# Reordering VectorE's and ScalarE's work inside a step of a pipelined attention stage

## The chip, the cores and the metric

The kernel runs on one core of one Trainium2 chip. The metric is the device time in microseconds (us); lower is better. Three runs of the kernel before gave 711.03 us as the median, from 709.82 to 712.80.

## The reference, cut to what matters

Three layers follow one another: causal attention with a cumulative bias, a mixture of experts with one expert per token, and a dense mixture over four experts. The change is in the first.

```python
# q, k, v: (2, 8, 576, 64) float32, s: (2, 8, 576)
scores = scale * np.matmul(q, k.transpose(0, 1, 3, 2))
cum = np.cumsum(np.maximum(s, 0.0), axis=-1)
bias = -(cum[:, :, :, None] - cum[:, :, None, :])
scores = np.where(causal, -1000000000.0, scores + np.minimum(bias, 0.0))
scores = scores - np.max(scores, axis=-1, keepdims=True)
attn = np.exp(scores)
attn = attn / (np.sum(attn, axis=-1, keepdims=True) + 1e-09)
x = np.matmul(attn, v)                      # then: x = moe(x), out = moe2(x)
```

## The kernel before

**Tiling.** The sixteen heads are worked in eight pairs; `hh` is 0 or 1 within a pair. The 576 rows of a head are cut into five row tiles, `ROWS = [64, 128, 128, 128, 128]`, which see `KEYS = [64, 192, 320, 448, 576]` keys because of the causal mask. One step is one row tile of both heads of a pair, so the attention stage has 40 steps, five to a pair. I call them step 0 to step 4 of a pair, by the row tile whose scores are made in it. Steps 0 and 1 have small score tiles, steps 3 and 4 large ones.

**Pipeline.** The work of a row tile is spread over four steps. With n the step now running, each engine executes, in the order in which it is written down:

- TensorE (`step`, L1345): the scores of tile n (L1292, and the mask, L1297) for both heads, the transposes of the probabilities of tile n-1 (`turn_probs`, L1324), the turning of the output of tile n-3 (`turn_out`, L1307), and probabilities times values of tile n-2 (`values`, L1340).
- VectorE (`step`, L951): the two maxima of tile n (`maximum`, L938: one instruction adds bias and scores and reduces, a short one reads the accumulator), with the guarded sums of tile n-2 (L957: row sums plus 1e-9, a tile of R x 2) between the two; then the copy of the second head's transposed probabilities of tile n-1 out of PSUM (`copy_probs`, L949), the reciprocal of the guarded sums (L966), and `normalise` of tile n-3 (L921, L925).
- ScalarE (`step`, L706): `gather_out` of tile n-3 (L686), `copy_probs` of the first head for tile n-1 (L695), the two exponentials of tile n (L702).
- GpSimd: a loop of its own. For each score tile it writes `bias = cum_bc - cum_col` (L557) into one of four buffers, as soon as the exponential four tiles earlier has released it. Behind the last four bias tiles of each pair (two of step 3, two of step 4) stands a quarter of a weight split (L540).

The scores of step n+1 overwrite the PSUM tiles of step n, so TensorE waits for both maxima of step n before it starts them (L1286, a wait on `max_ready`).

**Preparing the next pair.** q and k of the next pair are split in two parts, high and low. ScalarE makes the highs (`q_high` L669 in step 1, `k_high` L673 in step 2), VectorE the lows (`q_low` L900 in step 2, `k_low` L906 in step 3). The next pair's step 0 needs all four. SyncE's queue loads q and k of a later pair once the lows have been taken from the same buffers (`load_qk`, L362 and L363, a wait on `qk_lo`). In steps 0 and 1 ScalarE also makes half of a weight high each (L737), which GpSimd's splits need.

Of the kernel before, what the change touches and what calls it, by code (L numbers as in the profile page):

```python
# [16 lines left out]
NT = 5  # L17
# [39 lines left out]
PAIR_UNITS = UNITS // 2  # L57
# [5 lines left out]
def moe_chain_kernel(nc, q, k, v, s, wg, w1, w2, dp, u1, u2, out):  # L63
# [4 lines left out]
    with ExitStack() as ctx:  # L68
# [230 lines left out]
        def alone(eng):  # L299


            eng.sem_inc(m["passed"], 1)

        def unit(u):

            u %= PAIR_UNITS
            return u // NT, u % NT

        def next_pair(it, n):

            if n >= PAIR_UNITS or (isinstance(it, int) and it == ITERATIONS - 1 and n // NT == 1):
                return None
            return it * 2 + (n // NT + 1), 1 - n // NT
# [11 lines left out]
        def age(it, n, lag):  # L325

            u = n - lag
            if isinstance(it, int) and it == 0 and u < 0:
                return None
            return u if u < PAIR_UNITS else None  # L330
# [7 lines left out]
        def score_view(hh, R, K):  # L338

            if K > 512:  # L340
                return wide[hh][0:R, :].rearrange("p (a k) -> p a k", a=2)[:, :, 0:SPLIT]
            return wide[hh][0:R, 0:K]

        def key_view(t, R, K):

            return t[0:R, 0:K].rearrange("p (a k) -> p a k", a=2) if K > 512 else t[0:R, 0:K]
# [303 lines left out]
        def _(act):  # L650
# [12 lines left out]
            def q_high(pair, pl):  # L663

                own = (pair - pl) * 16
                act.wait_ge(qk_loaded[pl], own + 32)
                if not isinstance(pair, int):
                    alone(act)
                sc.activation(qT[pl][0][:, :], q_raw[pl][:, :], ACT.Copy, scale=SCALE).then_inc(m["qk_hi"], 1)  # L669

            def k_high(pl):

                sc.activation(kT[pl][0][:, :], k_raw[pl][:, :], ACT.Copy).then_inc(m["qk_hi"], 1)  # L673
# [8 lines left out]
            def gather_out(it, u):  # L682

                R = ROWS[unit(u)[1]]
                act.wait_ge(m["values_ready"], it * PAIR_UNITS + (u + 1))
                sc.activation(oT[u % 2][:, 0:R], bank[2 + u % 2][:, 0:R], ACT.Copy).then_inc(m["oT_ready"], 1)  # L686

            def copy_probs(it, u):

                i = unit(u)[1]  # L690
                n = min(i + 1, 4) * ROWS[i]
                act.wait_ge(m["turned_act"], it * PAIR_UNITS + (u + 1))
                if i == 4:
                    sc.activation(pT[0][u % 2][:, n:n + P], half[1][:, 0:P], ACT.Copy)
                sc.activation(pT[0][u % 2][:, 0:n], bank[0][:, 0:n], ACT.Copy).then_inc(m["pT_act"], 1)  # L695

            def exponents(it, u, hh):

                i, n = unit(u)[1], 2 * u + hh
                R, K, b = ROWS[i], KEYS[i], n % BIASES  # L700
                act.wait_ge(m["max_ready"], it * UNITS + (n + 1))
                sc.activation(probs[hh][i][0:R, 0:K], bias[b][0:R, 0:K], ACT.Exp, scale=-1.0,  # L702
                              bias=neg_max[b][0:R, :],
                              accum_out=sums[0:R, bass.ds(it * UNITS + n, 1)]).then_inc(m["exp_done"], 1)

            def step(it, n):  # L706
                turn_u, out_u = age(it, n, 1), age(it, n, 3)
                if out_u is not None:
                    gather_out(it, out_u)
                if turn_u is not None:  # L710
                    copy_probs(it, turn_u)
                if n < PAIR_UNITS:
                    exponents(it, n, 0)
                    exponents(it, n, 1)
                following = next_pair(it, n)
                if following is not None and n % NT == 1:
                    q_high(*following)
                if following is not None and n % NT == 2:
                    k_high(following[1])
                if n < PAIR_UNITS:  # L720
                    split_first(it, n)
# [155 lines left out]
        def _(dve):  # L877
# [19 lines left out]
            def q_low(pair, pl):  # L897

                dve.wait_ge(m["qk_hi"], pair * 2 + 1)
                ve.scalar_tensor_tensor(out=qT[pl][1][:, :], in0=q_raw[pl][:, :], scalar=SCALE, in1=qT[pl][0][:, :].bitcast(F32),  # L900
                                        op0=ALU.mult, op1=ALU.subtract).then_inc(m["qk_lo"], 1)
# [12 lines left out]
            def normalise(it, u):  # L914

                (pl, i), own = unit(u), it if u >= 0 else it - 1
                R = ROWS[i]
                dve.wait_ge(m["out_turned"], it * PAIR_UNITS + (u + 1))
                dve.wait_ge(m["inv_ready"], it * PAIR_UNITS + (u + 1))
                col = (own // 2) * (NT * XROW) + (own % 2) * (4 * D) + (i * XROW + pl * 2 * D)  # L920
                ve.tensor_tensor(x_flat[0:R, bass.ds(col, 2 * D)].rearrange("p (h d) -> p h d", h=2),  # L921
                                 bank[2 + u % 2][0:R, 0:P].rearrange("p (h d) -> p h d", h=2),
                                 inv[u % 2][0:R, :].unsqueeze(2).to_broadcast([R, 2, D]), ALU.mult)
                col = (own // 2) * (NT * LOGITS) + (own % 2) * (4 * E1) + (i * LOGITS + pl * 2 * E1)
                ve.tensor_tensor(logits_flat[0:R, bass.ds(col, 2 * E1)].rearrange("p (h e) -> p h e", h=2),  # L925
                                 bank[2 + u % 2][0:R, P:OUTW].rearrange("p (h e) -> p h e", h=2),
                                 inv[u % 2][0:R, :].unsqueeze(2).to_broadcast([R, 2, E1]),
                                 ALU.mult).then_inc(m["norm_done"], 1)

            def maximum(it, u, hh):  # L930

                i, n = unit(u)[1], 2 * u + hh
                R, K, b = ROWS[i], KEYS[i], n % BIASES
                dve.wait_ge(m["scores_ready"], it * UNITS + (n + 1))
                dve.wait_ge(m["bias_ready"], it * UNITS + (n + 1))
                alone(dve)
                scored = key_view(bias[b], R, K)
                ve.tensor_tensor_reduce(out=scored, in0=score_view(hh, R, K), in1=scored, scale=-1.0, scalar=3.0e38,  # L938
                                        op0=ALU.add, op1=ALU.min,
                                        accum_out=neg_max[b][0:R, :]).then_inc(m["max_ready"], 1)  # L940

            def copy_probs(it, u):

                i = unit(u)[1]
                n = min(i + 1, 4) * ROWS[i]
                dve.wait_ge(m["turned_dve"], it * PAIR_UNITS + (u + 1))
                if i == 4:
                    ve.tensor_copy(pT[1][u % 2][:, n:n + P], half[3][:, 0:P])
                ve.tensor_copy(pT[1][u % 2][:, 0:n], bank[1][:, 0:n]).then_inc(m["pT_dve"], 1)  # L949

            def step(it, n):  # L951
                turn_u, sum_u, out_u = age(it, n, 1), age(it, n, 2), age(it, n, 3)
                if n < PAIR_UNITS:
                    maximum(it, n, 0)
                if sum_u is not None:
                    R, own = ROWS[unit(sum_u)[1]], it if sum_u >= 0 else it - 1
                    ve.tensor_scalar(sums_eps[sum_u % 2][0:R, :],  # L957
                                     sums[0:R, bass.ds(own * UNITS + 2 * (sum_u % PAIR_UNITS), 2)], TINY, None,
                                     ALU.add).then_inc(m["sums_eps_ready"], 1)
                if n < PAIR_UNITS:  # L960
                    maximum(it, n, 1)
                if turn_u is not None:
                    copy_probs(it, turn_u)
                if sum_u is not None:
                    dve.wait_ge(m["sums_eps_ready"], it * PAIR_UNITS + (sum_u + 1))
                    ve.reciprocal(inv[sum_u % 2][0:R, :], sums_eps[sum_u % 2][0:R, :]).then_inc(m["inv_ready"], 1)  # L966
                if out_u is not None:
                    normalise(it, out_u)
                following = next_pair(it, n)
                if following is not None and n % NT == 2:  # L970
                    q_low(*following)
                if following is not None and n % NT == 3:
                    k_low(*following)
                if n == PAIR_UNITS:
                    partial_logits()
# [590 lines left out]
```

## Time and profile before

| | value |
|---|---|
| median of three runs | 711.03 us (709.82 to 712.80) |
| the profiled execution's own time | 707.46 us |
| its span | 705.6 us |
| mean granted TensorE clock | 0.984 |
| busy: TensorE 94%, VectorE 67%, ScalarE 43%, GpSimd 42% of the span | |
| the attention stage, first scores to last | 15.2 to 132.3 us |

"Busy" is the time in which an engine executes instructions. A row of the timeline gives the start, the duration, engine, line, operation, the tiles written and read, shapes and count; the brackets behind it give the idle time ahead of it and what ended that. "issue" there is time in which the engine waited for nothing that the profile shows. The kernel waits for a semaphore ahead of the scores with an instruction of its own, so the wait for the maxima shows mostly as issue ahead of L1292.

### The profile page before, as it was taken

Reading aid. Unit: us, or ns where it says so; the run is one execution under the profiler, and the core shown is the slowest. Engines: PE = TensorE matmul, PEld = TensorE weight load, DVE = VectorE, ACT = ScalarE, POOL = GpSimd, SP = SyncE. Lnnn points to the kernel's source line nnn. Section 1 sums busy time; section 2 is a strip of 40 time slices with the busy share of each in tenths; the row PEclk is TensorE's granted clock in tenths of the full one; section 3 lists DMA queues with packets and bytes.
Section 4 is the critical chain, followed back from the end, with each engine's and each line's share of the span. In section 5 each row is a group of like instructions: output and inputs, shape, how many; then the busy total and the mean of one; then the engine's idle time right before and its main releaser. Section 6 shows DMA issues by size and latency. Waiting matters only on the chain.

```text
span 705.6 us, 12710 instructions
## 1 busy us (share of the span) xinstructions
PE 665.1 (94%) x4576; PEld 599.6 (85%) x4577; DVE 469.9 (67%) x1099; ACT 304.7 (43%) x708; POOL 294.3 (42%) x279
## 2 busy tenths in 40 slices
PE   5988999779999999989699999999999999999996
PEld 5766777569999999989498899889988998899885
DVE  3688887647888888766765666466646654665463
ACT  2777777407777777524231333132313331332120
POOL 4777767353222222133605532553255225522514
PEclk9899999989999999999899999999999999999999
DMA  6524516238777777510001100110011001100003
GB/s 213 218 94 160 179 52 200 98 118 272 242 248 229 243 236 247 189 60 31 30 1 60 60 31 31 60 60 30 31 60 61 31 31 60 60 30 1 1 0 135
DMA packets 30089, 73.97 MB, mean 105 GB/s; under 512 B 5584, under 2 KB 5584, under 8 KB 30032
## 3 DMA queue, kind: packets, MB, share of 16 engines
q1 hardware_dynamic: 28128, 66.84, 28.3%
q0 software_dynamic: 1584, 5.15, 2.0%
q10 hardware_dynamic: 320, 1.22, 0.4%
q8 instruction: 36, 0.59, 0.4%
q14 instruction: 21, 0.17, 0.1%
HBM read 65.64 MB, written 7.55 MB: 104 GB/s over the span
## 4 chain that ended last, share of the span: by engine, by line
PE 87%; DVE 5%; issue 3%; POOL 2%; ACT 1%; DMA 1%; SPq 0%; DVEq 0%; POOLq 0%; ACTq 0%
PE wide L1525 27%; PE bank L1495 16%; PE bank L1403 6%; PE wide L1495 6%; PE wide L1417 6%; PE bank L1340 4%; PE wide L1292 3%; PE bank L1324 3%; PE bank L1405 3%; PE wide L1419 3%; PE bank L1307 2%; PE bank L1480 1%; PE bank L1267 1%; PE wide L1297 1%; DMA stages<-in_moe_w 1%
## 5 line engine op out<-in xcount | busy, mean ns | idle before, releaser
L1244 DVE SCALAR_TENSOR_TENSOR acc<-wide,p,acc 128x512 f32<-128x512 f32 x135 | 101.4, 751 | 72.6 <-PE wide L1525 72.6
L557 POOL TENSOR_TENSOR bias<-cum_bc,cum_col 64x64 f32<-64x64 f32 (+4 forms) x80 | 58.3, 738 | 32.1 <-ACT probs L702 27.0
L629 POOL TENSOR_TENSOR wr1l<-stages,wr1h 128x1024 fp32r<-128x1024 f32 x8 | 19.2, 2399 | 106.1 <-ACT wr1h L779 106.1
L1525 PE MATMUL wide<-wr0h,hT0h 128*128 128x512 f32 x144 | 57.6, 400 | 6.1 <-DVE acc L1242 6.1
L629 POOL TENSOR_TENSOR wr0l<-stages,wr0h 128x1024 fp32r<-128x1024 f32 x7 | 16.8, 2399 | 102.5 <-ACT wr0h L779 102.5
L938 DVE CUSTOM_DVE_ANT_0 bias<-wide,bias 64x64 f32<-64x64 f32 (+4 forms) x80 | 38.6, 484 | 29.7 <-PE wide L1297 20.1
L1525 PE MATMUL wide<-wr0h,hT0l 128*128 128x512 f32 x144 | 57.2, 397 | 0.0
L1525 PE MATMUL wide<-wr0l,hT0h 128*128 128x512 f32 x144 | 57.1, 396 | 0.0
L1525 PE MATMUL wide<-wr1h,hT1h 128*128 128x512 f32 x144 | 56.2, 390 | 0.0
L1525 PE MATMUL wide<-wr1h,hT1l 128*128 128x512 f32 x144 | 56.2, 390 | 0.0
L1525 PE MATMUL wide<-wr1l,hT1h 128*128 128x512 f32 x144 | 56.1, 389 | 0.0
L702 ACT ACTIVATE probs<-bias,neg_max 64x64 f32<-64x64 f32 (+4 forms) x80 | 44.6, 559 | 14.0 <-DVE neg_max L938 12.2
L854 ACT ACTIVATE spare<-bank 128x288 f32<-128x288 f32 x28 | 11.5, 411 | 76.7 <-PE bank L1495 76.7
L582 POOL TENSOR_TENSOR w_odd<-stages,w_odd 128x1024 fp32r<-128x1024 f32 x8 | 19.2, 2396 | 54.0 <-ACT w_odd L757 54.0
L1403 PE MATMUL bank<-xT,w_even 128*128 128x384 f32 x128 | 38.0, 360 | 1.3 <-DVE xT L1062 1.3
L1417 PE MATMUL wide<-h1T,w_even 128*128 128x384 f32 x128 | 38.6, 362 | 0.2 <-DVE h1T L1085 0.2
L1525 PEld LDWEIGHTS wide<-wr0h,hT0h 128*128 128x128 f32 x144 | 27.7, 192 | 12.5 <-DVE acc L1242 7.0
L1417 PE MATMUL wide<-h1T,w_odd 128*128 128x384 f32 x128 | 38.3, 361 | 0.0
L1403 PE MATMUL bank<-xT,w_odd 128*128 128x384 f32 x128 | 37.9, 360 | 0.0
L1069 DVE TENSOR_TENSOR w_odd<-stages,w_odd 128x1024 fp32r<-128x1024 f32 x24 | 31.3, 1303 | 8.1 <-ACT w_odd L757 8.1
L1340 PE MATMUL bank<-pT,v_nat 128*64 128x128 f32 (+1 forms) x480 | 34.5, 279 | 0.0
L757 ACT ACTIVATE w_odd<-stages 128x1024 fp32r<-128x1024 f32 x32 | 34.0, 1062 | 1.1 <-DMA stages<-in_moe_w 1.1
(296 smaller groups left out, 2151.1 us busy)
## 6 DMA issues: line engine op xcount, KB each, us to landing
stages<-in_moe_w SPq DMA_DIRECT2D x96, 512.0 KB, 4.2
cum_bc<-cum_dram SPq DMA_DIRECT2D x6, 576.0 KB, 7.7
x_rows<-x_slots SPq DMA_DIRECT2D x7, 384.0 KB, 4.5
v_nat<-in_v SPq DMA_DIRECT2D x8, 320.0 KB, 3.0
q_raw<-in_q SPq DMA_DIRECT2D x8, 288.0 KB, 3.0
k_raw<-in_k SPq DMA_DIRECT2D x8, 288.0 KB, 3.4
cum_bc<-cum_dram ACTq DMA_DIRECT2D x2, 576.0 KB, 4.7
x_dram<-x_nat SPq DMA_DIRECT2D x1, 1024.0 KB, 5.7
```

Of the source, the lines that this page charges most:

```text
L557: g.tensor_tensor(bias[u % BIASES][0:R, 0:K], cum_bc[0:R, bass.ds((4 * odd + 2 * pl + hh) * S, K)], cum_col[0:R, i, bass.ds(it * 4 + (2 * ...
L629: g.tensor_tensor(wr[r % 2][1][:, W2AT:ROUND_W], stage[slot], wr[r % 2][0][:, W2AT:ROUND_W].bitcast(F32), ALU.subtract).then_inc(m["w2_lo" ...
L702: sc.activation(probs[hh][i][0:R, 0:K], bias[b][0:R, 0:K], ACT.Exp, scale=-1.0, bias=neg_max[b][0:R, :], accum_out=sums[0:R, bass.ds(it * ...
L757: sc.activation(w_hi[par][:, u * PIECE:(u + 1) * PIECE], stage[u % 4][:, :], ACT.Copy).then_inc(m["hi_done"], 1)
L938: ve.tensor_tensor_reduce(out=scored, in0=score_view(hh, R, K), in1=scored, scale=-1.0, scalar=3.0e38, op0=ALU.add, op1=ALU.min, accum_out ...
L1069: ve.tensor_tensor(w_lo[par][:, c], stage[u % 4][:, :], w_hi[par][:, c].bitcast(F32), ALU.subtract).then_inc(lo_done[u % 4], 1)
L1244: ins = ve.scalar_tensor_tensor(out=acc[:, t, :], in0=y, scalar=p_, in1=acc[:, t, :], op0=ALU.mult, op1=ALU.add)
L1340: last = te.matmul(bank[2 + u % 2][h_ * D:(h_ + 1) * D, 0:R], v_nat[pl][:, j, h_ * D:(h_ + 1) * D], pT[h_][u % 2][:, j * R:(j + 1) * R], s ...
L1403: te.matmul(up_bank(ft), w1_of(w_hi[par], kk, ft * P, P), xT[:, kk, :, :].rearrange("p a k -> p (a k)"), start=(kk == 0), stop=False, skip ...
L1417: te.matmul(down_bank(dt), w_rows[0], h1T[:, f % (LAG + 1), :, :].rearrange("p a k -> p (a k)"), start=(f == 0), stop=False, skip_group_ch ...
L1495: last = te.matmul(UP[bk + x][:, 0:SEVENTH], wr[r % 2][st][:, w_], moving, start=(fresh and c == 0 and i == 0), stop=(c == 1 and i == 2), ...
L1525: last = te.matmul(half[2 + n % 2], hT[r % 2][st][:, b_, t * P:(t + 1) * P], wr[r % 2][mv][:, W2AT + b_ * DM:W2AT + (b_ + 1) * DM], start= ...
```

## The change

On VectorE the second maximum moves up to directly behind the first. The guarded sums move behind `copy_probs`, and `normalise` comes ahead of the reciprocal. `q_low` goes from step 2 to step 1, `k_low` from step 3 to step 2; ScalarE's `q_high` goes from step 1 to step 0 and `k_high` from step 2 to step 1.

```diff
@@ ScalarE, step @@
                 following = next_pair(it, n)
+                if following is not None and n % NT == 0:
+                    q_high(*following)
                 if following is not None and n % NT == 1:
-                    q_high(*following)
-                if following is not None and n % NT == 2:
                     k_high(following[1])
                 if n < PAIR_UNITS:
                     split_first(it, n)
@@ VectorE, step @@
                 if n < PAIR_UNITS:
                     maximum(it, n, 0)
+                    maximum(it, n, 1)
+                if turn_u is not None:
+                    copy_probs(it, turn_u)
                 if sum_u is not None:
                     R, own = ROWS[unit(sum_u)[1]], it if sum_u >= 0 else it - 1
                     ve.tensor_scalar(sums_eps[sum_u % 2][0:R, :],
                                      sums[0:R, bass.ds(own * UNITS + 2 * (sum_u % PAIR_UNITS), 2)], TINY, None,
                                      ALU.add).then_inc(m["sums_eps_ready"], 1)
-                if n < PAIR_UNITS:
-                    maximum(it, n, 1)
-                if turn_u is not None:
-                    copy_probs(it, turn_u)
+                if out_u is not None:
+                    normalise(it, out_u)
                 if sum_u is not None:
                     dve.wait_ge(m["sums_eps_ready"], it * PAIR_UNITS + (sum_u + 1))
                     ve.reciprocal(inv[sum_u % 2][0:R, :], sums_eps[sum_u % 2][0:R, :]).then_inc(m["inv_ready"], 1)
-                if out_u is not None:
-                    normalise(it, out_u)
                 following = next_pair(it, n)
+                if following is not None and n % NT == 1:
+                    q_low(*following)
                 if following is not None and n % NT == 2:
-                    q_low(*following)
-                if following is not None and n % NT == 3:
                     k_low(*following)
```

## Rows read from the trace of the kernel before

**Rows 1.** Windows, six middle pairs, last pair: PE, PEld, DVE, ACT, POOL, PEclk, DMA.

```profile
28.79:118.12 89.33, 80.93 (x876) 64.54 (x877) 71.31 (x289) 69.48 (x211) 65.93 (x84) 1.00 0.37 120
118.12:132.28 14.16, 13.35 (x147) 10.73 (x147) 9.66 (x47) 10.34 (x34) 9.23 (x12) 1.00 0.42 146
```

**Rows 2.** Waits of the attention stage: engine, line, released by: total us, times, longest.

```profile
PE wide L1292 <- issue: 10.6, 19, 1.0
```

**Rows 3.** Timeline of TensorE: first pair's end, then one middle pair from its step 1.

```profile
28.79 0.24 PE L1292 MATMUL wide<-kT1h,qT1h 64*64 64x64 f32 x2 [0.39 <-issue]
...
62.57 0.51 PE L1307 MATMUL bank<-turn_gate,oT 128*128 x2
...
64.25 0.41 PE L1292 MATMUL wide<-kT1h,qT1h 64*128 64x320 f32 x2
...
66.67 0.47 PE L1292 MATMUL wide<-kT1h,qT1h 64*128 64x448 f32 x2 [0.49 <-issue]
...
68.77 0.66 PE L1340 MATMUL bank<-pT,v_nat 128*64 128x128 f32 x8
70.28 0.40 PE L1292 MATMUL wide<-kT1h,qT1h 64*128 64x288 f32 x2 [0.85 <-issue]
...
73.69 0.24 PE L1292 MATMUL wide<-kT0h,qT0h 64*64 64x64 f32 x2 [0.22 <-DVE neg_max L938]
```

**Rows 4.** Timeline of VectorE in steps 2 to 4 of the same pair.

```profile
65.34 0.49 DVE L938 CUSTOM_DVE_ANT_0 bias<-wide,bias 128x320 f32<-128x320 f32 x1 [1.49 <-PE wide L1297]
...
65.75 0.42 DVE L957 TENSOR_SCALAR sums_eps<-sums 64x2 f32 x1
...
67.18 0.74 DVE L900 SCALAR_TENSOR_TENSOR qT0l<-q_raw,qT0h 128x576 fp32r<-128x576 f32 x1
67.93 0.62 DVE L938 CUSTOM_DVE_ANT_0 bias<-wide,bias 128x448 f32<-128x448 f32 x1
...
68.48 1.16 DVE L957 TENSOR_SCALAR sums_eps<-sums 128x2 f32 x1
69.55 0.61 DVE L938 CUSTOM_DVE_ANT_0 bias<-wide,bias 128x448 f32<-128x448 f32 x1
...
70.91 1.11 DVE L906 TENSOR_TENSOR kT0l<-k_raw,kT0h 128x576 fp32r<-128x576 f32 x1
71.94 0.76 DVE L938 CUSTOM_DVE_ANT_0 bias<-wide,bias 128x576 f32<-128x576 f32 x1
```

**Rows 5.** Timeline of GpSimd in steps 2 to 4 of the same pair.

```profile
67.00 1.51 POOL L540 TENSOR_TENSOR w_even<-stages,w_even 128x256 f32 x1
68.47 1.14 POOL L557 TENSOR_TENSOR bias<-cum_bc,cum_col 128x576 f32<-128x576 f32 x1
...
70.26 1.14 POOL L557 TENSOR_TENSOR bias<-cum_bc,cum_col 128x576 f32<-128x576 f32 x1
```

**Rows 6.** Timeline of VectorE in step 3 of the next pair.

```profile
83.59 0.17 DVE L957 TENSOR_SCALAR sums_eps<-sums 128x2 f32 x1
```

**Rows 7.** Timeline of VectorE at the end of step 2 of an earlier pair.

```profile
52.38 1.17 DVE L900 SCALAR_TENSOR_TENSOR qT1l<-q_raw,qT1h 128x576 fp32r<-128x576 f32 x1
```

**Rows 8.** Timeline of GpSimd at the same time.

```profile
52.20 0.73 POOL L540 TENSOR_TENSOR w_even<-stages,w_even 128x256 f32 x1
```

**Rows 9.** Timeline of TensorE in the last pair, steps 3 and 4.

```profile
126.41 0.47 PE L1292 MATMUL wide<-kT1h,qT1h 64*128 64x448 f32 x2 [0.75 <-issue]
...
129.02 0.40 PE L1292 MATMUL wide<-kT1h,qT1h 64*128 64x288 f32 x2
```

**Rows 10.** Timeline of VectorE in step 4 of the last pair.

```profile
130.47 0.76 DVE L938 CUSTOM_DVE_ANT_0 bias<-wide,bias 128x576 f32<-128x576 f32 x1 [0.74 <-PE wide L1297]
```

**Rows 11.** Timeline of ScalarE across steps 0 and 1 of the middle pair.

```profile
61.18 0.62 ACT L737 ACTIVATE w_even<-stages  x1
61.70 0.27 ACT L686 ACTIVATE oT<-bank 128x128 f32<-128x128 f32 x1
```

**Rows 12.** SyncE's queue: the load of k for the pair after next.

```profile
42.50 0.43 SPq L363 DMA_DIRECT2D k_raw<-in_k  x1
```

## The prediction

> **What bounds the kernel now.** I looked first at the windows of the attention stage, since only its order changes. Six middle pairs take 89.33 us at full clock and TensorE is busy for 80.93 of them [rows 1]; VectorE, at 71.31, and GpSimd, at 65.93, are never full. So TensorE sets the pace, with holes of 89.33 - 80.93 = 8.4 us in these six pairs. That is the cap on what the change can win there. The waits say where the larger holes are: ahead of the first score product of a step, 10.6 us in 19 times over the whole stage [rows 2].
>
> The timeline of one pair [rows 3] shows which steps have them. Ahead of the scores of step 3 TensorE idles 0.49 us, of step 4 0.85, of the next pair's step 0 0.22. Ahead of steps 1 and 2 there is none. Those scores wait for both maxima of the step before. VectorE's timeline [rows 4] shows why these are late:
> - Step 2: first maximum at 65.34 (0.49 long), then the guarded sums at 65.75 for 0.42, then the second maximum, then scores at 66.67.
> - Step 3: first maximum at 67.93, the guarded sums at 68.48 for 1.16, the second maximum at 69.55, ending at 70.16; scores at 70.28.
> - Step 4: its first maximum comes at 71.94, behind k_low, which took 1.11 (70.91 to 72.02).
>
> The same sums take 0.17 in the next pair [rows 6]. What stretches them is GpSimd: its bias tile runs 68.47 to 69.61 [rows 5], and the sums end at 69.64. An instruction of two columns costs a microsecond because it waits for a GpSimd instruction. Of the six middle pairs, four have step-3 sums of 1.15 to 1.16, one lies between, and one is the 0.17.
>
> The Trainium skill, "SBUF — State Buffer", section "Who interferes with whom", states this as a rule: tensor_scalar in its two-port modes, and any VectorE instruction with two SBUF inputs, contend with GpSimd, and whoever issues first holds the shared ports for the whole instruction. By that rule the change removes no wait. It puts the sums in another place, where they wait again, and moves k_low among other GpSimd instructions. The trace agrees on the sums [rows 4, 5]; it disagrees on q_low, as I come to below.
>
> **The change part by part,** on the pair of rows 3 to 5. No instruction is added or removed.
>
> *Step 0, q_high on ScalarE.* Estimated from the weight half, 512 columns in 0.62 [rows 11], its 576 columns take about 0.67. It stands ahead of the weight half at 61.18 (0.62 long) and of gather_out at 61.70, which ends at 61.97 [rows 11]. Gather_out then ends near 61.97 + 0.6 = 62.6. TensorE's turn_out, which reads it, started at 62.57 [rows 3]; with a semaphore's delay it starts near 62.65 to 62.75. I charge 0.1 us per pair to step 1, with ends 0 and 0.3. Its input is there: the load is issued a pair and more ahead, at 42.50 for a high made near 64 [rows 12]. It is now issued one step earlier (it waits for k_low), and the highs want it one step earlier too; nothing else in SyncE's queue changes order.
>
> *Step 1, k_high for q_high on ScalarE, q_low on VectorE.* The ScalarE work is equal to before. VectorE idles 1.49 us before the maximum at 65.34 [rows 4]. q_low is 0.74 long, and if it has to wait for the bias tile that GpSimd writes then, it ends near 65.3. So it is covered by the idle time, with at most 0.1 lost when that cover is thin. Taken: 0.
>
> *Step 2.* The second maximum follows directly and saves 0.42 - 0.16 = 0.26, so the scores of step 3 come 0.26 earlier; the hole of 0.49 has room for it. Between the maxima nothing is left that can wait for GpSimd. Behind them come the copy, the sums, normalise, reciprocal and now k_low. The copy ends near 66.75; the sums then wait until the split or bias tile of GpSimd ends at about 67.04 (GpSimd's next starts at 67.00 [rows 5]); normalise and reciprocal take 0.4, so k_low is up near 67.35, in the midst of the split begun at 67.00. This is the open point of the change:
> - If k_low waits, as q_low did in an earlier pair (1.17 instead of 0.74 [rows 7], against a split of 0.73 begun 0.18 before it [rows 8]), it starts at 67.73 and ends near 68.35. The split is 0.73 long when nothing holds it.
> - If it overtakes, as q_low does at 67.18 (0.74, while the split that started at 67.00 takes 1.51 [rows 4, 5]), it ends near 68.0. Five of the six q_low in the middle pairs did that. By the rule of the skill all should have waited; the recorded starts are not quite the order of issue.
>
> I take the wait: k_low is 0.35 behind the start of the split, twice as far as q_low ever was.
>
> *Step 3.* The scores start at 66.52 (66.67 + 0.10 - 0.26). From scores to the first maximum it takes 67.93 - 66.67 = 1.26 with VectorE free, so it could start at 67.78; with k_low in the way it starts at 68.3, two maxima of 0.62 bring the end to 69.54, and the scores of step 4 to 69.65. The step takes 3.12 instead of 70.28 - 66.67 = 3.61: 0.49 saved. If k_low doesn't stand in the way, the step is bound by TensorE: the last pair, without lows, needs 129.02 - 126.41 = 2.61 [rows 9]; with the additional time of a middle pair's turn_out I take 2.72, and 0.89 is saved.
>
> *Step 4.* k_low is gone from its head. The last pair shows 130.47 - 129.02 = 1.45 from scores to first maximum [rows 9, 10], this one 71.94 - 70.28 = 1.66. So 0.21 is saved, which is the size of the hole of 0.22 [rows 3]. The sums of step 3, now behind the copy near 69.95, find GpSimd in its split or in its bias tile, which starts at 70.26 [rows 5]. Even a wait for the whole of that tile (1.14) ends about where the first maximum wants VectorE, 69.65 + 1.45 = 71.1 plus some tenths of a microsecond. Taken: 0, with a possible loss of 0.5.
>
> *The rest.* Normalise ahead of the reciprocal costs nothing, as it reads the reciprocal of the step before; the reciprocal is used one step later.
>
> Sum for a pair with a full stall: -0.10 + 0.26 + 0.49 + 0.21 = 0.86; as the step-2 sums are shorter in two of the four I count 0.8. Four of them: 3.2. The pair in between gets half of the 0.49: 0.6. The pair without a stall in step 3 [rows 6] wins 0.26 + 0.21 - 0.10 and loses 3.12 - 2.72 = 0.40 to k_low: 0. The first pair gets back its last hole, 0.39 [rows 3]. The last pair has no lows; its hole ahead of step 3 is 0.75 [rows 9], from which 0.26 and the 0.26 by which it exceeds the middle pair's go: 0.5. In all 3.2 + 0.6 + 0.4 + 0.5 = 4.7 us.
>
> Behind the attention stage everything follows from its end by waits, so I let the 4.7 us through whole. The profiled execution would come from 707.46 to 702.8; the median of runs lies 3.57 above the profiled one, so I predict 711.03 - 4.7 = 706.3 us.
>
> **The rivals.**
>
> *A. k_low overtakes.* Then step 3 takes 2.72 in all middle pairs, another 0.40 for each of six: 4.7 + 2.4 = 7.1, or 703.9 us. For it: q_low, five times in six. Against it: the larger distance behind the split's start.
>
> *B. k_low loses twice.* At 67.73 GpSimd's next bias tile is due. If that takes the ports before the waiting k_low, k_low starts after another 1.14, at 68.87, and ends at 69.5. The first maximum of step 3 starts then, the second ends at 70.7, and the scores of step 4 come at 70.8: step 3 takes 4.25, 1.13 more than in the forecast. Six pairs: 6.8 us lost against 4.7 won, 713.1 us, slower. It decides from the point where k_low ends later than about 69.2. For it: the sums at 68.48 lost against a bias tile recorded 0.01 before [rows 4, 5]. Against it: k_low at 70.91 waited for the bias tile begun at 70.26 to end (71.40) and came next, before the split queued behind it, since it ended at 72.02 [rows 4, 5].
>
> *C. The time is given back.* The sums, normalise and k_low now form one block behind the copy, and any wait in it falls on the next step's first maximum. That is what the skill's rule of the held ports leads to. In rows: if half the pairs lose 0.5 in step 4 and 0.3 in step 1 (the ends above), 2.4 of the 4.7 are gone, and with 1 us lost behind the stage, where weights are streamed, 709.7 remains. For it: GpSimd has 65.93 us of work in 89.33. Against it: VectorE's idle time of 1.49 before step 2 [rows 4].
>
> **How the numbers follow.** Forecast 0.43, A 0.20, B 0.10, C 0.27. About 0.5%, 3.55 us, is what a measurement can tell from no change. The forecast lies 1.1 us beyond that: I give faster 0.36 of its 0.43, nearly all of A and little of C, together 0.58. Slower by over 0.5% would need B and some more: 0.05. The same: 0.37. The range reaches from just under A, 703.0, to 711.8, which leaves B and the far ends out.
>
> **What would show it.** In the profile after: score starts of steps 3 and 4 with holes near 0.2 and 0.4 instead of 0.49 and 0.85, and none ahead of step 0; second maxima starting where the first end; sums that still take up to 1.1 us, now without cost; k_low near 1.0 us in step 2, and the first maximum of step 3 0.5 us later than free. A k_low of 0.7 would be A, of 2 us B. Middle pairs should take 14.25 us instead of 14.89 on average. If they take 14.7 or more, the forecast is wrong.

## The result and the profile after

The changed kernel takes 704.56 us in the median of ten runs (702.27 to 706.66), the one before 710.68 in ten runs (708.76 to 712.80). The ratio is 0.9914, 95% interval 0.9896 to 0.9933: 6.1 us faster, with 4.8 to 7.4 in the interval. The profiled execution fell from 707.46 to 702.67 us, its span from 705.6 to 700.7.

The window of the six middle pairs, cut at the same places as in [rows 1] (columns: start and end, length, then PE, PEld, DVE, ACT, POOL, each with its count, PEclk, DMA share, GB/s):

```profile
27.42:111.62 84.20, 79.86 (x877) 64.17 (x878) 71.03 (x289) 67.47 (x213) 65.26 (x85) 1.00 0.38 120
```

The six pairs take 84.20 us instead of 89.33, 14.03 each instead of 14.89, with the same instructions on every engine. Of the 8.4 us of holes 4.3 are left. The other 1.1 of the 5.1 us is TensorE's busy time, 79.86 instead of 80.93; most of it lies in `turn_out`, where the same forty products take 8.5 us instead of 9.2. Why they got shorter isn't shown. The waits of the stage say the same of the score products (engine, line, releaser: total, times, longest), against 10.6 us in [rows 2]:

```profile
PE wide L1291 <- issue: 6.0, 16, 0.8
```

TensorE's timeline for the pair that answers to [rows 3] (line numbers are one lower):

```profile
58.43 0.36 PE L1291 MATMUL wide<-kT1h,qT1h 64*128 64x192 f32 x2
...
61.19 0.41 PE L1291 MATMUL wide<-kT1h,qT1h 64*128 64x320 f32 x2
...
63.29 0.47 PE L1291 MATMUL wide<-kT1h,qT1h 64*128 64x448 f32 x2 [0.22 <-issue]
...
66.37 0.40 PE L1291 MATMUL wide<-kT1h,qT1h 64*128 64x288 f32 x2 [0.48 <-issue]
...
69.52 0.24 PE L1291 MATMUL wide<-kT0h,qT0h 64*64 64x64 f32 x2
```

The holes ahead of steps 3, 4 and 0 were 0.49, 0.85 and 0.22; they are 0.22, 0.48 and none. Differences of these starts give the steps. I use such a table for every kernel below: the mean step over the six middle pairs, in us, from the start of the scores of one step to those of the next. The row "forecast" is the row "before" with the prediction's terms applied to it, 3.8 us in six pairs.

| kernel | step 0 | step 1 | step 2 | step 3 | step 4 | pair |
|---|---|---|---|---|---|---|
| before | 2.98 | 2.68 | 2.39 | 3.41 | 3.43 | 14.89 |
| changed | 2.98 | 2.76 | 2.10 | 3.05 | 3.14 | 14.03 |
| forecast | 2.98 | 2.78 | 2.17 | 3.12 | 3.20 | 14.25 |

VectorE's timeline over steps 2 to 4, which answers to [rows 4]:

```profile
62.28 0.49 DVE L938 CUSTOM_DVE_ANT_0 bias<-wide,bias 128x320 f32<-128x320 f32 x1 [0.94 <-POOL bias L557]
...
62.70 0.49 DVE L938 CUSTOM_DVE_ANT_0 bias<-wide,bias 128x320 f32<-128x320 f32 x1
...
63.44 0.45 DVE L960 TENSOR_SCALAR sums_eps<-sums 64x2 f32 x1
...
64.17 1.01 DVE L906 TENSOR_TENSOR kT0l<-k_raw,kT0h 128x576 fp32r<-128x576 f32 x1
65.10 0.61 DVE L938 CUSTOM_DVE_ANT_0 bias<-wide,bias 128x448 f32<-128x448 f32 x1
...
65.65 0.61 DVE L938 CUSTOM_DVE_ANT_0 bias<-wide,bias 128x448 f32<-128x448 f32 x1
...
66.66 0.25 DVE L960 TENSOR_SCALAR sums_eps<-sums 128x2 f32 x1
```

And GpSimd's beside it, as in [rows 5]:

```profile
62.94 0.94 POOL L557 TENSOR_TENSOR bias<-cum_bc,cum_col 128x448 f32<-128x448 f32 x1
63.83 0.74 POOL L540 TENSOR_TENSOR w_even<-stages,w_even 128x256 f32 x1
64.51 1.67 POOL L557 TENSOR_TENSOR bias<-cum_bc,cum_col 128x576 f32<-128x576 f32 x1
```

Read them together. The second maximum now starts where the first ends. The sums still wait: those at 63.44 end at 63.89, where GpSimd's tile ends (63.88). k_low is ready at 64.17, 0.34 behind the recorded start of the split, waits for it (64.57) and ends at 65.18; GpSimd's next tile, held in turn, takes 1.67 instead of 1.14. That is the forecast's course of events for k_low, and the first maximum of step 3 starts 0.5 later than it could.

**Where the rest of the profile's time went.** From the first scores to those of the last step the stage takes 108.73 us instead of 113.81, 5.1 less: 5.1 in the middle pairs, 0.6 in the last, 0.7 lost in the first. The first scores themselves were 2.0 us earlier, at 13.17 instead of 15.21, but that brought nothing: ScalarE waits at the end of step 0 for its first weights, in both kernels until about the same moment (17.49 before):

```profile
17.40 0.63 ACT L737 ACTIVATE w_even<-stages 128x512 fp32r<-128x512 f32 x1 [1.89 <-DMA stages<-in_moe_w]
```

So the last step's scores came 7.1 us earlier than before, and the end of the kernel only 4.9. Of these 2.2 us, 0.6 went while the first experts ran, 0.2 in the last rounds, and 1.4 in the first round of the third layer. There the granted clock was lower. TensorE idles 2.72 us just ahead of it in both kernels. In the changed one the matmuls behind that idle time (384 columns each) then start 0.32 us apart for a while, in the kernel before 0.17: the lower and the higher of the clock's two levels, 1.2 and 2.4 GHz. The windows (TensorE busy, count, PEclk) show fewer matmuls in the same ten microseconds, first the kernel before, then the changed one:

```profile
310.00:320.00 10.00, 10.00 (x58) 1.00 0.00 0
```

```profile
303.40:313.40 10.00, 10.00 (x50) 0.85 0.00 0
```

Eight matmuls of 58 are 1.4 us.

### The profile page after: what moved, and what is told of

Its sections match the earlier page's. It is cut to its first block, busy times and chain, and to the rows that moved or that the text cites. A ratio compares the mean times of both kernels' runs of the same rounds, so it can differ in the third digit from the quotient of the medians.

```text
span 700.7 us, 12710 instructions
## 1 busy us (share of the span) xinstructions
PE 665.0 (95%) x4576; PEld 598.8 (85%) x4577; DVE 470.1 (67%) x1099; ACT 302.7 (43%) x708; POOL 293.4 (42%) x279
## 3 DMA queue, kind: packets, MB, share of 16 engines
q10 hardware_dynamic: 320, 1.22, 0.5%
## 4 chain that ended last, share of the span: by engine, by line
PE 88%; DVE 3%; DMA 3%; issue 2%; ACT 1%; POOL 1%; SPq 0%; DVEq 0%; POOLq 0%; ACTq 0%
PE wide L1524 27%; PE bank L1494 16%; PE bank L1402 7%; PE wide L1416 6%; PE wide L1494 6%; PE bank L1339 5%; PE bank L1323 4%; PE wide L1291 4%; PE bank L1404 3%; PE wide L1418 3%; DMA stages<-in_moe_w 2%; PE bank L1306 2%; PE bank L1479 1%; PE wide L1296 1%; PE bank L1380 1%
## 5 line engine op out<-in xcount | busy, mean ns | idle before, releaser
L557 POOL TENSOR_TENSOR bias<-cum_bc,cum_col 64x64 f32<-64x64 f32 (+4 forms) x80 | 63.6, 804 | 30.4 <-ACT probs L702 25.8
L938 DVE CUSTOM_DVE_ANT_0 bias<-wide,bias 64x64 f32<-64x64 f32 (+4 forms) x80 | 36.9, 486 | 22.9 <-PE wide L1296 15.6
```

What stands on the lines that cost most here:

```text
L557: g.tensor_tensor(bias[u % BIASES][0:R, 0:K], cum_bc[0:R, bass.ds((4 * odd + 2 * pl + hh) * S, K)], cum_col[0:R, i, bass.ds(it * 4 + (2 * ...
```

## The experiments

Each profile gives the steps within a few hundredths of a microsecond; two profiles of the changed kernel (the last experiment) agree within 0.02 us in every mean step. The timed ratio is uncertain by about 0.2%. So where a few tenths per pair decide, the verdict rests on the steps. All ratios are against the kernel before.

**order_only: the new order, highs and lows where they were.**

```diff
-                if following is not None and n % NT == 0:
+                if following is not None and n % NT == 1:
                     q_high(*following)
-                if following is not None and n % NT == 1:
+                if following is not None and n % NT == 2:
                     k_high(following[1])
...
-                if following is not None and n % NT == 1:
+                if following is not None and n % NT == 2:
                     q_low(*following)
-                if following is not None and n % NT == 2:
+                if following is not None and n % NT == 3:
                     k_low(*following)
```

> The new order on VectorE (both maxima, copy, guarded sums, normalise, reciprocal), with highs and lows where they were. In the profile after the change the six middle pairs take 14.03 us each (2.98, 2.76, 2.10, 3.05 and 3.14 for steps 0 to 4), before 14.89. Theory 1 (the two halves need each other): steps 1 and 2 take 2.68 and 2.10; q_low, now behind the sums in step 2, comes later and waits for GpSimd, so step 3 takes about 3.1; k_low in step 3 comes behind the sums as well, meets GpSimd's second 128x576 bias tile and ends near 0.9 us after the first maximum of step 4 could start, so step 4 takes 3.6 to 3.95. A pair takes 14.5 to 14.9 and the kernel is 0 to 2.5 us faster than before. Theory 2 (additive): the order alone holds the gain of steps 2 and 3, a pair takes about 14.2 and the kernel is 4 to 5 us faster.

Measured: ratio 0.9961 (0.9947 to 0.9976), 2.8 us faster. Steps 3.04, 2.68, 2.10, 3.14, 3.70; pair 14.65. VectorE in steps 3 and 4:

```profile
66.61 1.01 DVE L900 SCALAR_TENSOR_TENSOR qT0l<-q_raw,qT0h 128x576 fp32r<-128x576 f32 x1
...
69.61 1.43 DVE L906 TENSOR_TENSOR kT0l<-k_raw,kT0h 128x576 fp32r<-128x576 f32 x1
70.96 0.75 DVE L938 CUSTOM_DVE_ANT_0 bias<-wide,bias 128x576 f32<-128x576 f32 x1
```

Steps 2 and 3 win as in the changed kernel, but k_low now waits longer than before (1.43 against 1.11 [rows 4]) and stands ahead of the largest maximum. Step 4 grows from 3.43 to 3.70. Theory 1's account of the pair holds, with step 4 at the short end of what it gave and the time just above its 0 to 2.5 us; the additive theory falls. Step 0 grew as well, from 2.98 to 3.04, which neither theory had.

**lows_only: highs and lows one step earlier, the order as before.** (The diff is that of order_only reversed, on the kernel before.)

> The order on VectorE as before, guarded sums between the maxima; only q_high, k_high, q_low, k_low one step earlier. Theory 1: step 1 grows by 0.08, steps 2 and 3 keep their stalled sums (2.4 and 3.6 where the sums meet a bias tile), step 4 shrinks by about 0.25. A pair takes 14.6 to 14.9; the kernel is 0 to 2 us faster than before. Theory 2 (most of the gain is k_low leaving the head of step 4 and the sums would have found room anyway): a pair takes 14.2 or less and the kernel is 4 us or more faster.

Measured: ratio 0.9957 (0.9942 to 0.9973), 3.1 us faster, between the 0 to 2 of theory 1 and the 4 of theory 2. Steps 2.98, 2.76, 2.31, 3.22, 3.24; pair 14.52. Four of the six pairs have a long step 3 (3.34 to 3.61), two a short one (2.60), where the sums happened to get ahead of GpSimd's tile. In one of these two the sums of step 4 waited instead (0.76), and step 4 took 3.65. A pair with the stall, on VectorE:

```profile
66.29 0.74 DVE L906 TENSOR_TENSOR kT0l<-k_raw,kT0h 128x576 fp32r<-128x576 f32 x1
67.04 0.62 DVE L938 CUSTOM_DVE_ANT_0 bias<-wide,bias 128x448 f32<-128x448 f32 x1
67.59 1.17 DVE L957 TENSOR_SCALAR sums_eps<-sums 128x2 f32 x1
```

The two halves alone give 0.24 and 0.37 us per pair, 0.61 together; the change gives 0.86. The missing quarter of a microsecond is k_low, which the new order makes worse where it stood (step 4 grew by 0.27 in order_only) and the move takes away.

**k_stays: the changed kernel, only k_high and k_low back in steps 2 and 3.**

```diff
-                if following is not None and n % NT == 1:
+                if following is not None and n % NT == 2:
                     k_high(following[1])
...
-                if following is not None and n % NT == 2:
+                if following is not None and n % NT == 3:
                     k_low(*following)
```

> The changed kernel with k_high back in step 2 and k_low back in step 3; q_high and q_low stay moved. Theory 1: step 3 loses k_low from its head and takes 2.7 (bound by TensorE), step 4 gets it and takes 3.6 to 3.8 instead of 3.14; a pair takes about 14.3 against 14.03, so the kernel is 1 to 2 us slower than the changed one. Rival (k_low in step 2 is the poorer place, since it waits for GpSimd's split there and holds step 3 at 3.05): step 4 stays near 3.2, a pair takes 13.8 and the kernel is 1 to 2 us faster than the changed one.

Measured: ratio 0.9908 (0.9891 to 0.9925), by timing the same as the changed kernel. Steps 3.02, 2.74, 2.10, 2.74, 3.60; pair 14.18, 0.15 longer than the changed one, 0.9 us in six pairs. VectorE in one pair:

```profile
66.85 0.18 DVE L960 TENSOR_SCALAR sums_eps<-sums 128x2 f32 x1
...
67.30 1.43 DVE L906 TENSOR_TENSOR kT0l<-k_raw,kT0h 128x576 fp32r<-128x576 f32 x1
```

The rival falls: step 4 loses 0.46 and step 3 wins 0.31. But the mean hides two cases. In four pairs the sums just ahead don't wait (0.16 to 0.18), k_low takes 1.37 to 1.43, and step 4 is 3.24 to 3.52. In the other two the sums wait too (1.12 and 1.20), k_low takes 1.01 behind them, and step 4 is 4.18 and 3.90. So where k_low waits alone, step 4 loses 0.23 on average; the rest of the 0.46 comes from the two pairs in which the sums wait as well. Theory 1 has the place right and the amount at the low end, too little for the timed runs to show.

**before_no_guard: the kernel before without the addition of 1e-9 to the row sums.**

```diff
                 if sum_u is not None:
                     R, own = ROWS[unit(sum_u)[1]], it if sum_u >= 0 else it - 1
-                    ve.tensor_scalar(sums_eps[sum_u % 2][0:R, :],
-                                     sums[0:R, bass.ds(own * UNITS + 2 * (sum_u % PAIR_UNITS), 2)], TINY, None,
-                                     ALU.add).then_inc(m["sums_eps_ready"], 1)
...
-                    ve.reciprocal(inv[sum_u % 2][0:R, :], sums_eps[sum_u % 2][0:R, :]).then_inc(m["inv_ready"], 1)
+                    ve.reciprocal(inv[sum_u % 5][0:R, :],
+                                  sums[0:R, bass.ds(own * UNITS + 2 * (sum_u % PAIR_UNITS), 2)]).then_inc(m["inv_ready"], 1)
```

(The reciprocals have five buffers instead of two, and `normalise` reads them accordingly.)

> The kernel before, without the instruction that adds 1e-9 to the row sums: the reciprocal reads the sums themselves (five buffers for the reciprocals instead of two). This prices the sums' wait where it stood. Theory 1 (a waiting instruction of two columns between the maxima makes the holes ahead of steps 3 and 4): step 2 takes 2.1 to 2.2, step 3 2.7, step 4 about 3.4; a pair takes about 14.0 and the kernel is 5 to 6 us faster than before, all of the change's gain. Rival (the wait for GpSimd goes over to the next instruction with SBUF inputs, q_low or k_low, and the holes stay): a pair takes 14.6 or more, the kernel is less than 2.5 us faster.

Measured: ratio 0.9929 (0.9907 to 0.9952), 5.0 us faster. Steps 2.98, 2.67, 2.10, 2.74, 3.71; pair 14.20. Taking out one two-column instruction, its wait together with its 0.15 us of work, shortens steps 2 and 3 by 0.96 together and lengthens step 4 by 0.28. Theory 1 holds for steps 2 and 3. In step 4 a part of the rival holds, and in a form that I hadn't foreseen; VectorE and GpSimd in step 4:

```profile
67.43 0.74 DVE L906 TENSOR_TENSOR kT0l<-k_raw,kT0h 128x576 fp32r<-128x576 f32 x1
68.53 0.76 DVE L938 CUSTOM_DVE_ANT_0 bias<-wide,bias 128x576 f32<-128x576 f32 x1 [0.35 <-PE wide L1293]
...
70.06 0.76 DVE L938 CUSTOM_DVE_ANT_0 bias<-wide,bias 128x576 f32<-128x576 f32 x1 [0.76 <-issue]
```

```profile
67.22 1.55 POOL L540 TENSOR_TENSOR w_even<-stages,w_even 128x256 f32 x1
68.73 1.14 POOL L557 TENSOR_TENSOR bias<-cum_bc,cum_col 128x576 f32<-128x576 f32 x1
```

k_low took the ports here, the split was held (1.55), and the bias tile that the second maximum reads was ready only at 69.87: the maximum waits 0.76 for GpSimd's work. In the pairs in which k_low waited instead (0.98 to 1.14), GpSimd's bias tile was held behind it, and step 4 took 3.49 to 3.80: whoever loses the ports, the maximum of step 4 pays.

**after_no_guard: the changed kernel without that addition** (the same instruction left out, two buffers kept).

> The changed kernel without the instruction that adds 1e-9 to the row sums; the reciprocal reads the sums themselves. It asks whether the sums' wait is really free in its new place. In the changed kernel they take 0.24 to 0.65 us in each step, and in step 2 they push k_low behind the next GpSimd split, where it waits. Theory 1 (the wait was moved, not removed, and still costs through k_low): k_low meets only the end of a bias tile and step 3 comes down from 3.05 to 2.6 to 2.75; a pair takes about 13.7 and the kernel is 1.5 to 2.5 us faster than the changed one, 8 us faster than before. Rival (behind the copy the wait is covered, k_low waits for GpSimd anyway): a pair stays at 13.9 to 14.05, the time within 1 us of the changed one.

Measured: 701.9 us, ratio 0.9886 (0.9862 to 0.9909), 8.1 us faster than before. Steps 2.98, 2.76, 2.10, 2.57, 3.24; pair 13.65. The same spot on VectorE as above:

```profile
63.23 0.15 DVE L962 RECIPROCAL inv<-sums 64x2 f32 x1
63.30 0.73 DVE L906 TENSOR_TENSOR kT0l<-k_raw,kT0h 128x576 fp32r<-128x576 f32 x1
64.06 0.62 DVE L938 CUSTOM_DVE_ANT_0 bias<-wide,bias 128x448 f32<-128x448 f32 x1
```

k_low is up before GpSimd's bias tile ends (63.38), gets the ports ahead of the split, takes 0.73, and step 3 falls from 3.05 to 2.57. So the sums were not free in their new place. Their wait, with their 0.15 us of work, reached the critical path through k_low: 0.38 us per pair net, as step 4 grew by 0.10. TensorE is now busy for 79.97 of the 81.89 us of the six pairs, so little is left to win there. Theory 1 holds. The kernel leaves the 1e-9 out; as every row sum holds exp(0) = 1 for its maximum, adding 1e-9 in float32 should leave it as it is. It has the shortest pair and the lowest median of all versions that I ran; its interval overlaps with that of the changed kernel, so by time alone the step ahead of it isn't sure.

**small_splits: GpSimd's weight splits in the stage cut to 8 columns of 256.** It leaves most of the low parts of the first expert's weights at zero.

```diff
-                n = PIECE // 4
+                n = 8
...
+            ve.memset(w_lo[0][:, :].bitcast(F32), 0.0).then_inc(m["lows_cleared"], 1)
```

> The changed kernel with the weight splits that GpSimd makes in the attention stage cut to 8 columns of 256 each (the low part of the first expert's weights is zeroed by one memset ahead of the stage and left at that apart from these columns). It asks what k_low waits for in step 2. Theory 1 (the split of 0.73 that starts ahead of it): k_low takes about 0.75 instead of 1.01, the first maximum of step 3 starts up to 0.5 earlier and step 3 takes 2.6 to 2.8 instead of 3.05; a pair about 13.7. Rival (the bias tile holds it as well, since GpSimd is then up with its next one, 1.14 long): k_low takes 1.0 or more and step 3 stays at 3.0 or grows.

Measured in one profile (709.17 us, with a memset ahead of the stage that lengthens its first pair): steps 2.98, 2.76, 2.10, 3.36, 3.14; pair 14.33. VectorE and GpSimd:

```profile
68.38 1.62 DVE L907 TENSOR_TENSOR kT0l<-k_raw,kT0h 128x576 fp32r<-128x576 f32 x1
```

```profile
67.86 0.20 POOL L540 TENSOR_TENSOR w_even<-stages,w_even 128x8 f32 x1
...
68.24 1.15 POOL L558 TENSOR_TENSOR bias<-cum_bc,cum_col 128x576 f32<-128x576 f32 x1 [0.18 <-ACT probs L703]
```

My theory falls, the rival holds. With less work on GpSimd k_low takes 1.62 instead of 1.01: GpSimd runs ahead, and k_low meets the start of a tile of 1.15 instead of the rest of a split of 0.74. What counts is which instruction is under way when k_low is up, not how busy GpSimd is.

**highs_idle: q_high and k_high again in steps 1 and 2, but between gather_out and copy_probs.**

```diff
                 if out_u is not None:
                     gather_out(it, out_u)
+                following = next_pair(it, n)
+                if following is not None and n % NT == 1:
+                    q_high(*following)
+                if following is not None and n % NT == 2:
+                    k_high(following[1])
                 if turn_u is not None:
                     copy_probs(it, turn_u)
```

> The changed kernel with q_high in step 1 and k_high in step 2 again, but ahead of ScalarE's copy of the transposed probabilities (behind gather_out), where ScalarE waits for TensorE. The lows stay in steps 1 and 2. Theory 1 (q_high in step 0 delays gather_out and with it turn_out): step 1 goes from 2.76 back to 2.68, the rest stays; a pair takes 13.95 and the kernel is 0.5 us faster than the changed one, within the noise of timing, to be read from the steps. Rival (the lows then wait for the highs): step 2 or step 3 grows by 0.2 or more.

Measured: ratio 0.9910 (0.9885 to 0.9936). Steps 2.98, 2.68, 2.10, 2.97, 3.14; pair 13.87. Step 1 is back at 2.68, so q_high in step 0 did cost 0.08. The trace shows it at turn_out, which waits for gather_out: it starts 1.10 us behind the scores of step 1 in the changed kernel and 0.99 here (59.53 against 58.43, 59.68 against 58.69). Step 3 fell by another 0.08, which theory 1 had left alone. By time it can't be told from the changed kernel.

**best: both edits.**

> Both together: no guarded sums, highs in ScalarE's idle time. If the two add, a pair takes 13.6 to 13.7 and the kernel is 2 to 3 us faster than the changed one, 8 to 9 us faster than before. If TensorE's own work is the limit from here on (its busy time in six pairs of the kernel before was 80.93 us, 13.49 a pair), no more than 0.5 a pair can come.

Measured: ratio 0.9906 (0.9881 to 0.9931). Steps 2.98, 2.67, 2.10, 2.79, 3.16; pair 13.70. They don't add. Without the addition a pair took 13.65; with q_high moved as well, step 3 is 2.53 in one pair and up to 2.91 in others, and k_low takes about 1.0 us in the mean instead of 0.73. Everything came 0.08 earlier, and in four of the six pairs k_low is recorded 0.12 to 0.19 behind the start of the split and waits again.

**recip_first: the changed kernel with the reciprocal ahead of normalise.**

```diff
+                if sum_u is not None:
+                    dve.wait_ge(m["sums_eps_ready"], it * PAIR_UNITS + (sum_u + 1))
+                    ve.reciprocal(inv[sum_u % 2][0:R, :], sums_eps[sum_u % 2][0:R, :]).then_inc(m["inv_ready"], 1)
                 if out_u is not None:
                     normalise(it, out_u)
```

> The changed kernel with the reciprocal ahead of normalise again, as before the change. Theory 1 (that swap does nothing): all steps as in the changed kernel, within 0.02 us. Rival (the reciprocal waits for the semaphore of the sums just ahead of it and holds normalise and k_low up): k_low starts 0.1 to 0.2 later and step 3 or step 4 grows by that.

Measured in one profile: steps 2.99, 2.80, 2.10, 3.09, 3.14; pair 14.12, 0.09 longer. The swap isn't quite neutral. VectorE and GpSimd in step 1:

```profile
61.65 1.32 DVE L900 SCALAR_TENSOR_TENSOR qT0l<-q_raw,qT0h 128x576 fp32r<-128x576 f32 x1
```

```profile
61.42 0.93 POOL L557 TENSOR_TENSOR bias<-cum_bc,cum_col 128x448 f32<-128x448 f32 x1 [1.26 <-ACT probs L702]
```

q_low comes 0.23 behind the bias tile and waits for it (1.32). In the changed kernel it comes level with it (60.59 against 60.60) and takes 0.74 in all middle pairs. The idle time ahead of step 2 hides most of the wait, not all.

**after_again: the changed kernel once more, for a profile.**

> The changed kernel once more, for one profile. Its first profile shows the granted clock at 0.85 in the ten microseconds behind 303.4 us, in which the kernel before has 1.00, and gained 4.8 us where the medians of the timed runs gained 6.1. Theory 1 (where that stretch falls is chance, from execution to execution): the steps of the middle pairs repeat within 0.02 us (2.98, 2.76, 2.10, 3.05, 3.14), and the stretch may be missing. Rival (the shorter attention stage causes it): it is there again at the same distance behind the attention stage.

Measured: 702.36 us. The middle pairs repeat (2.98, 2.76, 2.10, 3.05, 3.14). The stretch at a lower clock is there again:

```profile
303.00:313.00 10.00, 9.93 (x48) 0.83 0.00 0
```

So it came in two profiles of two of the changed kernel. The shorter stage by itself doesn't explain it: small_splits, whose stage is no shorter than before (114.1 us from the first scores to the last step's, against 113.8), has such a stretch too, and k_stays, whose stage is 4.1 us shorter, has none. Of all kernels profiled only k_stays and the one before have none; the idle time of 2.7 us ahead of it is the same in all. Why it comes stays open. The profile of the kernel before, at 707.46 us, lies below all ten of its timed runs (708.76 and more), so it may be that one that is not typical; that would explain why the timed runs gain 1.3 us more than the profiles, but it is argued, not shown.

## Why the prediction was right, and where it was off

- *What bounds the kernel, and the sums' wait*: right. The holes ahead of steps 3 and 4 came for the most part from a two-column instruction that waited for GpSimd; before_no_guard shows it by taking it out. The cap of 8.4 us took TensorE's busy time as fixed, and it fell by 1.1.
- *Sums that wait "now without cost"*: wrong. They reached the next step through k_low, and after_no_guard prices them at 0.38 us per pair. The forecast of step 3 held this cost without naming it, as it put k_low behind the waiting sums. They took 0.16 to 0.65 us in the middle pairs, not up to 1.1.
- *Step 0 and 1, q_high*: 0.10 charged, 0.08 measured; highs_idle confirms the path through gather_out. *q_low in step 1*: 0, and it is covered.
- *Step 2*: 0.26 forecast for the pair of rows 3 to 5, 0.32 measured (2.42 to 2.10), 0.29 on average.
- *Step 3*: k_low waits for the split, as taken. Forecast 3.12, measured 3.05 on average and 3.08 in this pair. Rivals A and B, in which k_low overtakes or loses twice, didn't occur in any middle pair; A is what after_no_guard does, by another way.
- *Step 4*: 3.20 forecast, 3.14 measured; no loss from the sums behind the copy.
- *The sum* is the term that was mis-sized: 3.8 us for the six middle pairs, 5.1 measured. A pair with a full stall was worked out as 0.86 and cut to 0.8; the four won 0.97 to 1.03 each, 0.8 us more in all. In the pair that I read, step 2 won 0.32, step 3 0.53 and step 4 0.26, each a little more than its term. The pair in between got 0.6 and won 0.75. The pair without a stall got 0 and won 0.37: its step 4 had been 3.61, longer than in the pair that I read, and lost 0.47 instead of 0.21. I had applied one pair's steps to all. That the measured mean over all six is 0.86 too is chance.
- *First and last pair*: 0.5 for the last, 0.6 measured. For the first 0.39; from the moment at which ScalarE has its weights (17.49 and 17.40) to the scores of the second pair it was 11.30 and is 10.02, 1.3 less. I had counted one of its holes.
- *Everything behind the stage follows*: wrong in the profile by 2.2 us, mostly the lower clock in the third layer. The stage ended 7.1 us earlier, not 4.7, and the two misses nearly cancelled: that the profiled execution, 702.67, met the 702.8 of the forecast is luck. In the medians of the timed runs the gain is 6.1 us against 4.7 forecast, 704.56 against 706.3, inside the range.
- *Rival C, the time given back*: it was there in part. The Trainium skill's rule ("SBUF — State Buffer", "Who interferes with whom") says that whoever issues first gets the shared ports for the whole instruction, and that the other blocks. The trace agrees on the blocking in the new places too: the sums of 0.45 at 63.44 and k_low of 1.01 at 64.17 end with GpSimd's instruction or 0.6 behind it. after_no_guard prices what the sums gave back in this way, their own work with it, at 0.38 us per pair, 2.3 us in six.

## What to carry to other kernels

Between two instructions on which another engine waits, put nothing that can wait for a third engine, however small it is: two columns took up to 1.16 us in the kernel before. A move and a reordering are worth trying together: alone they gave 0.24 and 0.37 us per pair, together 0.86, because the new order alone made k_low's old place worse. When holes are hundredths to tenths of a microsecond, read the steps of several periods from the trace; the pairs differ, and the timed median can't tell such versions apart.

## What I had not expected of the hardware

- The reciprocal on the same two columns never waited: 0.15 us each, in the midst of GpSimd's tiles too, where the addition on the same data took up to 1.20.
- Who gets the ports isn't the order of recorded starts. With GpSimd's instruction recorded up to 0.21 us earlier, the VectorE instruction with two SBUF inputs sometimes got through (0.74) and sometimes waited: in the kernel before it got through in five pairs out of six, at 0.17 to 0.19; in best, all four at 0.12 to 0.19 waited (1.15 to 1.22). From 0.22 on it waited whenever GpSimd's instruction had more than 0.2 us left. And in lows_only the sums recorded at 67.59, while the instruction ahead of them was still ending, waited 1.17 us for a tile recorded at 67.58.
- Less work on GpSimd made the middle pairs slower (14.33 against 14.03), as it shifted the meeting.
- In all kernels with q_high moved into step 0 or ahead of the copy, except after_no_guard, the first scores come at 13.2 to 13.6 us instead of 15.1 to 15.6. I don't know why; it doesn't shorten the kernel, as ScalarE waits for its weights behind it.
